# Squares kept by tiles of 128 tokens, with the copies around them reordered

**Profiler page.** The page is one execution under the profiler, slowest core; times in us unless marked ns, Lnnn a source line. Parts: engine busy times, 40 slices in busy tenths (PEclk is TensorE's granted clock), DMA queues, the critical chain, the costliest instruction groups (busy, mean ns, idle before and its releaser), DMA issues.

```text
span 886.0 us, 16655 instructions
## 1 busy us (share of the span) xinstructions
PE 855.7 (97%) x6644; PEld 811.6 (92%) x6644; DVE 583.8 (66%) x753; ACT 396.4 (45%) x613; POOL 133.0 (15%) x133
## 2 busy tenths in 40 slices
PE   8997999999998899999999999999998799999998
PEld 7876778888898899999999999999998799999997
DVE  5655455566468757579778779666676796565660
ACT  4544434555444223234565555443444654344440
POOL 2685780210033001023000000000000000000000
PEclk9999999999999999999999999999999899999999
DMA  8878784653343433324876325554439895455441
GB/s 264 301 241 285 251 279 148 189 148 118 113 134 102 140 107 129 116 96 158 295 236 204 109 72 188 215 187 176 175 140 306 303 253 163 144 149 161 143 120 48
DMA packets 128333, 157.39 MB, mean 178 GB/s; under 512 B 33168, under 2 KB 97424, under 8 KB 127376
## 3 DMA queue, kind: packets, MB, share of 16 engines
q1 hardware_dynamic: 100528, 126.01, 43.4%
q10 hardware_dynamic: 22624, 13.77, 5.5%
q0 software_dynamic: 5120, 16.78, 5.3%
HBM read 98.74 MB, written 57.79 MB: 177 GB/s over the span
## 4 chain that ended last, share of the span: by engine, by line
PE 85%; DMA 9%; DVE 2%; issue 1%; SPq 1%; ACT 1%; DVEq 0%; ACTq 0%
PE banks L1322 48%; PE banks L1335 20%; PE ps_kv L669 4%; PE ps_w L758 4%; PE ps_proj L656 3%; PE ps_num L686 3%; DMA stage<-d_dram 2%; DMA d_dram<-stage 2%; DMA r_dram<-stage 2%; PE ps_num L693 1%; PE ps_t L677 1%; DMA wo_raw<-wo_sum_dram 1%; DMA stage<-r_dram 1%; DVE x_lo L161 1%; PE ps_kv L671 1%
## 5 line engine op out<-in xcount | busy, mean ns | idle before, releaser
L1322 PE MATMUL banks<-x_hi,w_hi 128*128 128x384 f32 x672 | 172.7, 338 | 13.9 <-ACT ex_first L1471 8.5
L1322 PE MATMUL banks<-x_hi,w_lo 128*128 128x384 f32 x672 | 171.8, 336 | 0.0
L1322 PE MATMUL banks<-x_lo,w_hi 128*128 128x384 f32 x672 | 171.6, 336 | 0.0
L1322 PEld LDWEIGHTS banks<-x_hi,w_hi 128*128 128x128 f32 x672 | 122.0, 189 | 16.4 <-ACT ex_first L1471 8.8
L161 DVE TENSOR_TENSOR g_lo<-g_raw,g_hi 128x1024 fp32r<-128x1024 f32 (+1 forms) x84 | 112.5, 1355 | 32.5 <-ACT g_hi L155 31.9
L1322 PEld LDWEIGHTS banks<-x_lo,w_hi 128*128 128x128 f32 x672 | 122.4, 189 | 0.0
L1322 PEld LDWEIGHTS banks<-x_hi,w_lo 128*128 128x128 f32 x672 | 122.2, 189 | 0.0
L155 ACT CAST g_hi<-g_raw 128x1024 fp32r<-128x1024 f32 (+1 forms) x84 | 95.5, 1159 | 31.3 <-DMA g_raw<-g_dram 30.5
L1335 PE MATMUL banks<-wo_hi,g_hi 128*128 128x256 f32 x504 | 71.0, 283 | 1.7 <-ACT out_second L1471 1.1
L1335 PE MATMUL banks<-wo_lo,g_hi 128*128 128x256 f32 x504 | 70.7, 283 | 0.0
L1335 PE MATMUL banks<-wo_hi,g_lo 128*128 128x256 f32 x504 | 70.7, 283 | 0.0
(11 more groups left out here) (125 smaller groups left out, 1277.6 us busy)
## 6 DMA issues: line engine op xcount, KB each, us to landing
g_raw<-g_dram SPq DMA_DIRECT2D x45, 512.0 KB, 4.6
g_raw<-g_dram SPq DMA_DIRECT2D x21, 768.0 KB, 4.3
g_dram<-gate_c SPq DMA_DIRECT2D x48, 192.0 KB, 1.9
g_dram<-ex_first SPq DMA_DIRECT2D x24, 384.0 KB, 3.0
g_dram<-ex_second SPq DMA_DIRECT2D x24, 384.0 KB, 3.4
w_raw<-in_w SPq DMA_DIRECT2D x28, 256.0 KB, 3.6
g_dram<-gate_sum SPq DMA_DIRECT2D x36, 192.0 KB, 1.9
stage<-r_dram SPq DMA_DIRECT2D x32, 144.0 KB, 3.2
```

Of the source, the lines that this page charges most:

```text
L1322: done = pe.matmul(bank, w, x, start=(i in (P1, P2, P5) and m == 0 and k == 0), stop=(m == 2 and k == inner - 1), skip_group_check=True)
```

**Starting point.**

| quantity | before |
|---|---|
| median of 3 runs | 888.46 us |
| the profiled execution's own time | 887.84 us |
| its span | 886.0 us |
| TensorE busy | 855.7 us (97%) |
| VectorE, ScalarE busy | 583.8 us, 396.4 us |
| mean granted clock of TensorE | 0.994 |
| 0 to 250 us: TensorE busy | 239.16 us |
| 250 to 300 us: TensorE busy | 44.60 us |
| 515 to 695 us: TensorE busy | 171.54 us |
| 695 to 725 us: TensorE, VectorE busy | 28.89 us, 29.74 us |
| 725 to 886 us: TensorE busy | 156.78 us |
| wait of TensorE for `zq` (L795) | 1.7 us in two waits |

**Reference program.**

```python
def phi(x):
    proj = np.einsum('bhsd,df->bhsf', x, w_phi)
    proj = proj - np.max(np.abs(proj), axis=-1, keepdims=True)
    return np.concatenate([np.exp(proj), np.exp(-proj)], axis=-1)
q_p, k_p = phi(q), phi(k)
kv = np.einsum('bhsf,bhsd->bhfd', k_p, v)
num = np.einsum('bhsf,bhfd->bhsd', q_p, kv)
den = np.einsum('bhsf,bhf->bhs', q_p, np.sum(k_p, axis=2))[..., None] + 1e-06
x = (num / den).transpose(0, 2, 1, 3).reshape(2304, 512)
x = ((x @ w1) * (x @ w2)) @ w3 @ w_out          # 512 -> 1024 -> 512
h = np.maximum(x @ w_in, 0.0)                   # 512 -> 2048
out = (h * h) @ moe2_w_out                      # 2048 -> 512
```

**Change tried.** The squares' tiles in SBUF and their place in DRAM are ordered by 128 tokens, so a load of an output tile reads runs of 4 KB (512 B before) and a store writes runs of 1 KB. The instructions that write these tiles get a strided view. Beside that, three orders change: in the attention `spread_rden` stands ahead of `store_x`, with a second `xt` buffer; in the gate steps 1 and 2 the splits for the next steps move; and in the last expand step the copies `s3`, `c22` and `c21` stand ahead of splits for the output stage.

```diff
+        self.xt = [first_xt, at("xt1", [P, 2, HALF], 78)[:, :, :]]
...
 def make_xt(dve, ff, n, s):
     dve.wait_ge(ff.rb_loaded, 32 * (n + 1))
-    dve.wait_ge(ff.x_stored, 16 * n)
-    dve.tensor_tensor(ff.xt, ff.num[s][:, :, 0:HALF], ff.rb, ALU.mult).then_inc(ff.xt_made, 1)
+    if not (isinstance(n, int) and n < 2):
+        dve.wait_ge(ff.x_stored, 16 * (n - 1))
+    dve.tensor_tensor(ff.xt[s], ff.num[s][:, :, 0:HALF], ff.rb, ALU.mult).then_inc(ff.xt_made, 1)
...
             def odd_pair(i):
                 first_den(2 * i + 1, 1)
-                store_x(sp, ff, 2 * i - 2, x_dram)
                 spread_rden(sp, ff, 2 * i - 1, r_dram)
+                store_x(sp, ff, 2 * i - 2, 0, x_dram)
                 load_piece(1, w3_dram[i + 1], PIECE_W3 + i + 1)
                 last_den(2 * i + 1, 1)
...
-        ex_sum = at("ex_sum", [P, 2, TB], 39)
+        ex_sum = at("ex_sum", [P, TOKEN_TILES, 2, P], 39)
...
+        def as_tile(q, bank):
+
+            return bank.rearrange("p (t n) -> p t n", n=P) if stage(q) == EXPAND else bank
...
-                        sp.dma_start(g2_dram[s, i, :, 2 * n:2 * n + 2, :], tile[:, :, :]).then_inc(e, 16)
+                        sp.dma_start(g2_place(s, i, n), tile[:, :, :, :].rearrange("p t r c -> p t (r c)")).then_inc(e, 16)
+
+            def g2_place(s, i, n):
+                return g2_dram[s, i, :, :, n, :, :].rearrange("t p r c -> p t (r c)")
...
-                sp.dma_start(g2.raw[g2.slot(k, i)][:, :, :], g2_dram[s, i, :, :, tile * P:(tile + 1) * P])\
+                sp.dma_start(g2.raw[g2.slot(k, i)][:, :, :], g2_dram[s, i, tile].rearrange("p n r c -> p (n r) c"))\
...
 # ScalarE, gate steps
-                next_set(t, 0, 4 if t == 1 else 2)
+                if t != 1:
+                    next_set(t, 0, 2)
                 s3(a)
                 s3(b)
-                next_set(t, 4 if t == 1 else 2, COMBOS)
+                next_set(t, 0 if t == 1 else 2, COMBOS)
...
 # ScalarE, expand steps
+                s3(a)
+                s3(b)
                 if t == STEPS - 1:
                     for i in (P1, P2):
                         g2_hi(act, 0, i)
-                    wo_hi(act, P5)
-                    g2_hi(act, 0, P6)
-                s3(a)
-                s3(b)
...
-                if t == STEPS - 1:
-                    g2_hi(act, 0, P5)
                 c21(a)
                 c21(b)
+                if t == STEPS - 1:
+                    wo_hi(act, P5)
+                    for i in (P6, P5):
+                        g2_hi(act, 0, i)
...
 # VectorE, gate steps
-                if t == 1:
-                    next_set(t, 0, 2)
+                if t == 2:
+                    next_set(t, 0, 1)
                 if t in (1, 2):
                     gate_sums(t - 1)
                 c21(a)
                 c21(b)
-                if t != 1:
+                if t != 2:
                     next_set(t, 0, 1)
-                if t == 0:
+                if t in (0, 1):
                     next_set(t, 1, 2)
...
 # VectorE, expand steps
+                c22(a)
+                c22(b)
                 if t == STEPS - 1:
                     g2_s2(0)
-                c22(a)
-                c22(b)
...
-        g2_dram = nc.dram_tensor("g2_dram", (SUPERS, COMBOS, P, KF2 // 2, TB), F32, kind="Internal").ap()
+        g2_dram = nc.dram_tensor("g2_dram", (SUPERS, COMBOS, TOKEN_TILES, P, UNIT_PAIRS, 2, P), F32, kind="Internal").ap()
```

More of the change, by code:

```diff
@@ L250, in __init__ @@
         after = 2 * pair
-        self.rb, self.xt = (self.stage[:, o:o + SEQ].rearrange("p (c n) -> p c n", c=2)
-                            for o in (after, after + SEQ))
+        self.rb, first_xt = (self.stage[:, o:o + SEQ].rearrange("p (c n) -> p c n", c=2)
+                             for o in (after, after + SEQ))
+        self.xt = [first_xt, at("xt1", [P, 2, HALF], 78)[:, :, :]]
         self.den, self.den_eps, self.rden = (self.stage[:, o:o + RUN]
@@ L460, in make_last_xt, with store_x @@
            .then_inc(ff.last_xt_made, 1)
-def store_x(sp, ff, n, x_dram):
+def store_x(sp, ff, n, s, x_dram):
     sp.wait_ge(ff.xt_made, n + 1)
     sp.dma_start(x_dram[n % PAIRS_PER_BATCH, :, bass.ds(n // PAIRS_PER_BATCH * SEQ, SEQ)],
-                 ff.xt.rearrange("p c t -> p (c t)")).then_inc(ff.x_stored, 16)
+                 ff.xt[s].rearrange("p c t -> p (c t)")).then_inc(ff.x_stored, 16)
 def attention(nc, ins, ident_dram, x_dram, d_dram, r_dram, w2_sum_dram, wo_sum_dram, raw, ff, sem):
@@ L585, in sync @@
             first_den(3, 1)
-            store_x(sp, ff, 0, x_dram)
             spread_rden(sp, ff, 1, r_dram)
+            store_x(sp, ff, 0, 0, x_dram)
             load_piece(1, w3_dram[2], PIECE_W3 + 2)
@@ L592, in even_pair @@
                 first_den(2 * i, 0)
-                store_x(sp, ff, 2 * i - 3, x_dram)
                 spread_rden(sp, ff, 2 * i - 2, r_dram)
+                store_x(sp, ff, 2 * i - 3, 1, x_dram)
                 last_den(2 * i, 0)
@@ L616, in sync @@
             first_den(PAIRS - 1, 1)
-            store_x(sp, ff, PAIRS - 4, x_dram)
             spread_rden(sp, ff, PAIRS - 3, r_dram)
+            store_x(sp, ff, PAIRS - 4, 0, x_dram)
             last_den(PAIRS - 1, 1)
-            store_x(sp, ff, PAIRS - 3, x_dram)
+            store_x(sp, ff, PAIRS - 3, 1, x_dram)
             sp.wait_ge(raw.lo, PIECE_W3 + KF1)
@@ L627, in sync @@
             load_den(sp, ff, PAIRS - 1, 1, d_dram)
-            store_x(sp, ff, PAIRS - 2, x_dram)
+            store_x(sp, ff, PAIRS - 2, 0, x_dram)
             spread_rden(sp, ff, PAIRS - 1, r_dram)
@@ L935, in feed_forward @@
         gate_sum = [at(f"gate_sum{i}", [P, TB], 203 + 1.5 * i) for i in range(3)]
-        ex_first = [[at(f"ex_first{e}{g}", [P, 2, TB], (27, 15)[e] + 3 * g) for g in range(2)] for e in range(2)]
-        ex_second = [[at(f"ex_second{e}{g}", [P, 2, TB], (33, 21)[e] + 3 * g) for g in range(2)] for e in range(2)]
-        ex_sum = at("ex_sum", [P, 2, TB], 39)
+        ex_first = [[at(f"ex_first{e}{g}", [P, TOKEN_TILES, 2, P], (27, 15)[e] + 3 * g) for g in range(2)] for e in range(2)]
+        ex_second = [[at(f"ex_second{e}{g}", [P, TOKEN_TILES, 2, P], (33, 21)[e] + 3 * g) for g in range(2)] for e in range(2)]
+        ex_sum = at("ex_sum", [P, TOKEN_TILES, 2, P], 39)
         out_first = [at(f"out_first{e}", [P, 2, HALF_D], (12, 36)[e]) for e in range(2)]
@@ L984, in tiles @@
             a, b = ex_first[t % 2][g], ex_second[t % 2][g]
-            return a[:, 0, :], b[:, 0, :], a[:, 1, :], b[:, 1, :]
+            return a[:, :, 0, :], b[:, :, 0, :], a[:, :, 1, :], b[:, :, 1, :]
         def product_done(engine, q, i):
@@ L1063, in store_sums @@
                 else:
-                    rows = slice(2 * n, 2 * n + 2)
-                    sums = [(P5, g2_dram[s, P5, :, rows, :], ex_sum[:, :, :]),
-                            (P7, g2_dram[s, P7, :, rows, :], ex_second[t % 2][0][:, :, :])]
+                    sums = [(P5, g2_place(s, P5, n), ex_sum[:, :, :, :].rearrange("p t r c -> p t (r c)")),
+                            (P7, g2_place(s, P7, n), ex_second[t % 2][0][:, :, :, :].rearrange("p t r c -> p t (r c)"))]
                 for k, (i, to, tile) in enumerate(sums):
@@ L1459, in s1 @@
                     act.wait_ge(c22_done, q - 1)
-                act.copy(tiles(q)[2], y_bank(q)).then_inc(s1_copied, 1)
+                act.copy(tiles(q)[2], as_tile(q, y_bank(q))).then_inc(s1_copied, 1)
             def s2(q):
@@ L1465, in s2 @@
                     tile_free(act, q)
-                act.copy(tiles(q)[1], y_bank(q)).then_inc(s2_copied, 1)
+                act.copy(tiles(q)[1], as_tile(q, y_bank(q))).then_inc(s2_copied, 1)
             def s3(q):
@@ L1470, in s3 @@
                 act.wait_ge(c11_done, q + 1)
-                act.copy(tiles(q)[2], y_bank(q)).then_inc(s3_copied, 1)
+                act.copy(tiles(q)[2], as_tile(q, y_bank(q))).then_inc(s3_copied, 1)
             def c21(q):
@@ L1476, in c21 @@
                 if stage(q) == EXPAND:
-                    act.activation(tiles(q)[2], y_bank(q), ACT.Relu).then_inc(c21_copied, 1)
+                    act.activation(tiles(q)[2], as_tile(q, y_bank(q)), ACT.Relu).then_inc(c21_copied, 1)
                     act.wait_ge(c21_copied, q - 2 * MIX_FIRST + 1)
@@ L1636, in c11 @@
                 out_, _, kept, _ = tiles(q)
-                dve.tensor_tensor(out_, kept, z_bank(q), ALU.add).then_inc(c11_done, 1)
+                dve.tensor_tensor(out_, kept, as_tile(q, z_bank(q)), ALU.add).then_inc(c11_done, 1)
                 if stage(q) == EXPAND:
@@ L1644, in c22 @@
                 _, _, kept, out_ = tiles(q)
-                dve.tensor_tensor(out_, kept, z_bank(q), ALU.add).then_inc(c22_done, 1)
+                dve.tensor_tensor(out_, kept, as_tile(q, z_bank(q)), ALU.add).then_inc(c22_done, 1)
                 if stage(q) == EXPAND:
@@ L1652, in c12 @@
                 kept = tiles(q)[1]
```

(6 more changed lines are left out.)

**After the run.** New time over old: 1.0046, so close to no change.

The changed kernel takes 894.11 us (median of 16 runs, 888.6 to 902.1), the kernel before 888.59 us beside it (16 runs, 884.4 to 893.59). The ratio is 1.0046 with a 95% interval of 1.0024 to 1.0068: about 4 us slower, where 876 us was forecast.

What follows compares the result with a forecast made beforehand. TensorE was taken as the bound, busy 855.7 of 886.0 us, leaving about 30 us idle to win. Gains of 6 + 3.5 + 3 = 12.5 us from 888.46 gave 876.0 us, between 871.0 and 882.0.

Steps and rivals of the forecast that it cites:

- the seam: Last expand step into output stage: copies put first remove the 8.5 us wait and about 1.5 us at half clock; net 6 us.
- the gate: Gate stage: step 1 copies and step 2 weight halves move ahead; 3.5 us taken from two waits of 2.3 us.
- the attention: Attention: reciprocals' spread no longer queues behind a store of tokens; 3 us taken from waits of 6.5 and 1.7 us.
- the size of the return: First output tile: late fifth and next weight blocks, each costing VectorE about 2.3 us, give back 4 us.
- The prediction's own other side: Whole 10 us of the seam return; strided accesses and 1 KB stores delay expand's buffers: 892 us; 0.03 chance of slower.
- The 4 KB loads and 1 KB stores: Crowded stretch: 4 KB loads instead of 512 B shorten transfers a little; stores' shorter runs hide behind products; no size given.

**Why the prediction was wrong.**

The prediction was 876 us as a sum of three gains (6 us at the seam of expand and output stage, 3.5 us in the gate, 3 us in the attention) from 888.46 us. Measured was 1.0046 of the kernel before, some 4 us slower, so about 17 us are missing. None of the three came as sized: the seam kept about 2 us of 6, the gate won none of its 3.5 and the attention none of its 3. That is 10.5 us, and each part has its cause below. What made the kernel slower on top of that, 5 to 6 us, is likely the attention's new order and is not settled.

**The main cause that the forecast gain did not come: the wait that was removed stood beside a chain of transfers that was as long as before, so most of it came back one stage later.** In the last expand step TensorE waited 8.5 us for copies that ScalarE held behind the cast of a late weight block. With the copies first, mix and expand are shorter in every trace, 262.7 to 263.7 us instead of 272.7 and 272.8: 9.7 us in the mean. But the output stage is longer, 194.2 to 196.3 us instead of 187.6 and 187.8 (193.5 us with its first copy moved ahead): about 7.6 us come back. The seam keeps 2 us of the 10. The load of the weight block of the product P7, fifth in the order, shows why: ScalarE's cast of it, which waits for that load, began 0.5 us ahead of the output stage's first product before (697.71 and 698.20 us) and 10.0 us behind it after (707.60 and 697.64). With this reorder alone, in the kernel before, the ratio was 0.9956 (0.9929 to 0.9983) and the output stage took 195.5 us, so it is not the squares' new places that take the gain back.

The step that failed is the size of the return. The prediction took 4 us and not 7.6: it let the late weight blocks hold up only the products that multiply by them. In the trace the cast of P7's block stands in ScalarE's program ahead of the first copy of the output stage, which the third product needs; the cast idled 4.69 us for its transfer, and TensorE 6.28 us for the copy, and then two groups of matmuls took 2.04 and 1.91 us instead of 1.12. It is the same trap as the one removed, one block further on. The Trainium skill, PSUM — Partial Sum Buffer, section "Engine vs sequencer instructions", says that the queues of ScalarE and VectorE are strictly first in, first out; the trace agrees, the copy following its cast at 709.40 us.

P7's block may be loaded only when the stores of the last expand step but one have landed, and from the first of those stores to that load it was 13.96 us before, 14.00 us after, and 13.4 to 14.5 us in every trace. TensorE's stall had been hiding that chain, not lengthening it. Moving the first output copy ahead of this cast as well gave an output stage of 193.5 us instead of 195.1: only 1.6 us. TensorE then waited 3.4 us for a low half of squares that VectorE makes behind the late block of P5. Whether more reordering on VectorE would win the rest, no run shows.

The prediction's own other side, all 10 us of the seam coming back and the new layout delaying the expand stage, was put at 892 us with a chance of 0.03 for a slower kernel. It is near the 894.11 us measured, but only its first half is what happened, and that in part: from 515 to 695 us TensorE was busy for 180.00 of 180 us after the change, so nothing delayed the expand stage there.

**The 4 KB loads and 1 KB stores did nothing that the stages show.** The prediction called the loads a small help and the stores hidden, and nothing in the traces is against it: with the last step reordered and the squares in their old places the output stage took 195.5 us, with the new places 195.3 us in the mean of six traces. No run has the new places alone. In the output stage a load of squares landed after 3.6 us in the median instead of 4.4, but TensorE hardly waited for these loads before. The Trainium skill, DMA: Bandwidth & Descriptors, section "Specifications", gives 512 B as the least transfer for line rate, the run length of the old loads; the traces do not bear that out fully, the same 512 KB landing 0.8 us sooner in runs of 4 KB.

**The gate: two waits of 2.3 us, forecast to shrink by 3.5 us; the stage came out no shorter.** The wait on ScalarE's copy went. But on VectorE the low half of the next tokens had been made ahead of the gate's sums, and the change put it behind them. VectorE's timeline before, then after:

```profile
270.64 2.44 DVE L161 TENSOR_TENSOR x_lo<-x_raw,x_hi 128x768 fp32r<-128x768 f32 x2
273.00 0.55 DVE L1683 TENSOR_TENSOR gate_sum<-gate_c,gate_c 128x384 f32<-128x384 f32 x1
```

```profile
276.22 1.52 DVE L1694 TENSOR_TENSOR gate_sum<-gate_c,gate_c 128x384 f32<-128x384 f32 x1
277.77 2.09 DVE L1696 TENSOR_TENSOR gate_sum<-gate_c,gate_sum 128x384 f32<-128x384 f32 x1
279.89 0.56 DVE L1698 TENSOR_TENSOR gate_sum<-gate_c,gate_sum 128x384 f32<-128x384 f32 x1
...
281.76 1.82 DVE L161 TENSOR_TENSOR x_lo<-x_raw,x_hi 128x768 fp32r<-128x768 f32 x2
```

TensorE then waited 3.4 us for `x_lo` instead of 2.3 us for the copy (and 0.8 us for `x_lo`). Some 2.5 of the 3.4 us are, by estimate, the slowness of the first two sums: 1.52 and 2.09 us instead of 0.55 and 0.56. They take as long in every trace with the new gate orders and 0.55 and 0.56 us in every one with the old, where they come after GpSimd's sums and not beside them. The other wait stayed (2.5 us for 2.3): it moved from the first weight block of the next step, made earlier, to the second, which was not. With the old gate orders in the changed kernel the 3.4 us went and the 2.3 us returned. Over ten traces the gate takes 189.7 us in the mean under the new orders (188.7 to 191.4) and 188.9 us under the old (187.8 to 189.8): no gain, and a loss of 1 us that the spread does not separate from nothing. The failed step was to count what moved forward and not what it was moved behind.

**The attention: 3 us forecast, none came.** The prediction said that the spread of the reciprocals queued behind the store of the tokens. SyncE's issues before do not show the spread held up by the store's issue; with them the instruction of VectorE that precedes the reciprocals:

```profile
47.69 0.33 SPq L420 DMA_DIRECT2D stage<-d_dram  x1
50.66 0.53 SPq L413 DMA_DIRECT2D d_dram<-stage  x1
51.23 0.43 SPq L465 DMA_DIRECT2D x_raw_dram<-stage  x1
54.47 0.25 DVE L439 TENSOR_SCALAR stage<-stage 128x9 f32<-128x9 f32 x1 [1.78 <-DMA stage<-d_dram]
55.04 0.33 SPq L428 DMA_DIRECT2D r_dram<-stage  x1
...
75.25 1.29 SPq L431 DMA_DIRECT2D stage<-r_dram  x2
76.65 0.55 SPq L413 DMA_DIRECT2D d_dram<-stage  x1
```

The store (51.23) is issued while the load of the denominators (47.69) is still on its way: VectorE waits for that load until 54.47, and the spread at 55.04 waits for VectorE, not for the store. After the change:

```profile
73.02 0.32 SPq L430 DMA_DIRECT2D r_dram<-stage  x1
77.61 1.30 SPq L433 DMA_DIRECT2D stage<-r_dram  x2
79.40 0.37 SPq L468 DMA_DIRECT2D x_raw_dram<-xt  x1
79.88 0.56 SPq L415 DMA_DIRECT2D d_dram<-stage  x1
```

Now it stands between the reciprocals' loads (77.61) and the store of the next denominators (79.88), which is on the round trip: 2.27 us in this pair instead of 1.40 (75.25 to 76.65 before). Over the first seven pairs this hop is 17.2 to 17.8 us in the five traces with the new order, and 12.2 to 13.2 us in the four with the old one: 5 us longer. What the new order wins is the trip of the reciprocals to DRAM, 23.1 us in the mean (20.6 to 27.1) instead of 26.8 (25.7 to 28.0). Over all fifteen pairs the trip is 36.6 to 43.1 us instead of 45.2 to 48.2, and the hop 41.5 to 42.4 instead of 30.6 to 33.0. So the store's old place did lengthen the reciprocals' trip, as the prediction said, by 3.7 us over the first seven pairs; the failed step was to put its new place at nothing, which cost 5. With the store moved behind the denominators' trip the hop fell to 12.4 us, and the trip was 27.3 us again; one pair of that trace:

```profile
54.35 1.29 SPq L433 DMA_DIRECT2D stage<-r_dram  x2
55.69 0.61 SPq L567 DMA_DIRECT2D raw<-in_w  x1
56.35 0.53 SPq L415 DMA_DIRECT2D d_dram<-stage  x1
62.66 0.32 SPq L422 DMA_DIRECT2D stage<-d_dram  x1
63.02 0.60 SPq L468 DMA_DIRECT2D x_raw_dram<-stage  x1
```

**What stays open.** From the traces, 2 us won at the seam and at most about 1 us lost in the gate make a gain of 1 to 2 us; the change measured 1.0046, and in two further series 1.0019 (0.9995 to 1.0043) and 1.0069. The timed runs put the difference on the attention's order: on one chip the change took 1.0069 (1.0042 to 1.0096) in six executions from 884.87 to 897.79 us, with the old order 1.0014 (0.9988 to 1.0039), with the store behind 1.0016 (0.9995 to 1.0037), so 4 to 5 us by the medians. Against it stand the attention part alone at 1.0001 (0.9965 to 1.0036) and the traces, where its hops cost only 1 us net and the attention ends between 236 and 247 us under either order. But a trace is one execution. In all ten, the execution's own time less the start of the first gate product is 648 to 652 us, so a time is long or short mostly as its attention is; and the traces of the third series of the change and of the store behind are the fastest executions of their series (884.87 us where the median is 894.63, and 885.83 where it is 889.93). They cannot show what the typical execution lost. That the store's place costs the hop 5 us is shown; that it costs the kernel 4 to 5 us is likely and not settled.

Nor is the attention the only thing left: on one chip the reorder of the last expand step alone took 0.9956 and the change with the attention's old order 0.9998 (0.9968 to 1.0029). These two differ by the squares' new places, the gate orders and the second token buffer, the intervals overlap, and no run takes the 4 us between them apart; in their traces 647.9 and 648.9 us follow the first gate product.

**What to carry to other kernels.**

Before counting a wait as won, follow what the engine behind it waits for: here a cast that had idled for its transfer was taken out of TensorE's way, and the small copy behind the next such cast inherited 6.3 of the 8.5 us. When an instruction is moved, price the place where it lands, not only the place it leaves: here a store cost a round trip 3.7 us over seven pairs where it stood ahead of the spread, and 5 us between the two hops behind it. The attention's end differed by 11 us between traces of nearly the same program, so compare stage lengths over several traces before building a cause on them, and see where the traced execution lies among the timed ones.

**What the runs showed of the hardware.**

Two of VectorE's sums of 128x384 (276.22 and 277.77 us) took 1.52 and 2.09 us instead of 0.56 us, beside GpSimd's own sums; the timeline of GpSimd in the changed kernel:

```profile
275.46 1.85 POOL L360 TENSOR_TENSOR x_raw<-x_raw,x_raw 128x768 f32<-128x768 f32 x1 [16.15 <-DVE x_raw L351]
277.27 2.17 POOL L361 TENSOR_TENSOR x_raw<-x_raw,x_raw 128x768 f32<-128x768 f32 x1
```

The first sum after GpSimd's last took 0.56 us again. And the attention ended anywhere from 235.8 to 247.1 us with nearly the same program. The scatter arises in its first half, where each pair's round trips through DRAM run beside the preparation of weights: from the first store of reciprocals to the eighth it is 106.6 to 117.7 us in these ten traces, and the next five take 67.6 to 69.8 us.
